# The order of VectorE's and ScalarE's work within a chunk of a linear-attention stage

**Trace summary.** How to read it: one execution, slowest core, us unless ns; L and a number is a source line. 1 busy time by engine, 2 the same in 40 slices (tenths; PEclk the granted TensorE clock), 3 DMA queues, 4 the chain that set the end, 5 groups by cost and what they waited for, 6 DMA issues and landing times.

```text
span 365.3 us, 7442 instructions
## 1 busy us (share of the span) xinstructions
PE 344.3 (94%) x3091; PEld 328.5 (90%) x3091; DVE 214.2 (59%) x376; ACT 168.6 (46%) x347; POOL 91.1 (25%) x98
## 2 busy tenths in 40 slices
PE   5888879788999999999999999899999999999996
PEld 4778778674999999999999999779999997999996
DVE  7866987355886768777475881683155308405530
ACT  2468778614447373837272562275211337521122
POOL 5973795012120202111020001746300004400000
PEclk9999999898999999999999999999999999999999
DMA  7979979821778595959594600500300120000012
GB/s 236 401 247 375 388 269 358 310 67 43 249 271 262 171 339 204 348 190 348 176 306 159 223 22 23 161 16 22 109 0 3 43 86 2 0 2 0 0 45 86
DMA packets 30533, 59.90 MB, mean 164 GB/s; under 512 B 2737, under 2 KB 18226, under 8 KB 30498
## 3 DMA queue, kind: packets, MB, share of 16 engines
q1 hardware_dynamic: 23426, 45.83, 35.6%
q10 hardware_dynamic: 5216, 7.87, 6.2%
q0 software_dynamic: 1856, 5.70, 5.2%
HBM read 48.97 MB, written 10.42 MB: 163 GB/s over the span
## 4 chain that ended last, share of the span: by engine, by line
PE 76%; ACT 9%; DVE 8%; issue 3%; DMA 2%; ACTq 0%; POOL 0%; DVEq 0%; POOLq 0%
PE bank L1315 23%; PE bank L1317 23%; PE bank L1316 23%; ACT X L1032 5%; ACT state L1040 3%; DVE scores L704 3%; PE bank L1189 2%; PE bank L1323 1%; DMA XG<-y_dram,y_pos 1%; PE bank L1460 1%; DVE state_sum L719 1%; DVE X L724 1%; PE bank L1246 1%; PE bank L1250 1%; PE bank L1258 1%
## 5 line engine op out<-in xcount | busy, mean ns | idle before, releaser
L417 DVE TENSOR_TENSOR w_l<-raw,w_h 128x1536 fp32r<-128x1536 f32 x29 | 50.4, 1758 | 9.7 <-ACT w_h L412 9.7
L412 ACT ACTIVATE w_h<-raw 128x1536 fp32r<-128x1536 f32 x32 | 47.0, 1484 | 12.8 <-DVE inv L803 7.7
L1317 PE MATMUL bank<-xT_h,w_l 128*128 128x256 f32 x186 | 52.6, 283 | 0.0
L1316 PE MATMUL bank<-xT_l,w_h 128*128 128x256 f32 x186 | 52.6, 283 | 0.0
L1315 PE MATMUL bank<-xT_h,w_h 128*128 128x256 f32 x186 | 52.6, 283 | 0.0
L1315 PE MATMUL bank<-w_h,hT_h 128*128 128x384 f32 x128 | 43.4, 339 | 0.0
L1317 PE MATMUL bank<-w_h,hT_l 128*128 128x384 f32 x128 | 42.9, 335 | 0.0
L1316 PE MATMUL bank<-w_l,hT_h 128*128 128x384 f32 x128 | 42.8, 334 | 0.0
L618 POOL DMA_INDIRECT x_in<-x_dram,inv x16 | 17.5, 1093 | 96.2 <-PE bank L1323 86.6
L1099 ACT ACTIVATE hT_h<-bank 128x512 fp32r<-128x512 f32 x28 | 16.6, 593 | 48.8 <-PE bank L1317 48.8
L1317 PEld LDWEIGHTS bank<-xT_h,w_l 128*128 128x128 f32 x186 | 35.7, 192 | 0.0
(11 more groups left out here) (213 smaller groups left out, 804.7 us busy)
## 6 DMA issues: line engine op xcount, KB each, us to landing
raw<-w SPq DMA_DIRECT2D x28, 768.0 KB, 6.5
vN<-v_tok SPq DMA_DIRECT2D x6, 576.0 KB, 6.6
rT<-r_feat SPq DMA_DIRECT2D x6, 512.0 KB, 7.0
kT<-k_feat SPq DMA_DIRECT2D x6, 512.0 KB, 8.5
kN<-k_tok SPq DMA_DIRECT2D x6, 512.0 KB, 9.3
raw<-w ACTq DMA_DIRECT2D x4, 768.0 KB, 10.4
y_dram<-y_out SPq DMA_DIRECT2D x16, 192.0 KB, 2.0
y_dram<-zero SPq DMA_DIRECT2D x1, 2496.0 KB
```

The lines of the kernel that those rows point to most:

```text
L412: nc.scalar.activation(parts[n][3], raw_of(n), ACT.Copy).then_inc(s_high, 1)
L417: eng.tensor_tensor(low, raw_of(n), high.bitcast(F32), ALU.subtract).then_inc(s_low[kind], 1)
L1316: mm(dst, left_h, right_l, start=False, stop=False)
L1317: return mm(dst, left_l, right_h, start=False, stop=(k == last_k))
```

**Timings so far.**

| | before |
|---|---|
| median of 3 runs | 373.34 us (368.5 to 377.13) |
| time of the profiled execution | 367.06 us |
| its span in the trace | 365.3 us |
| TensorE busy | 344.3 us (94%) |
| VectorE busy | 214.2 us (59%) |
| ScalarE busy | 168.6 us (46%) |
| GpSimd busy | 91.1 us (25%) |

**Task.**

```python
for t in range(S):                                  # attention
    cur = einsum('bhd,bhe->bhde', u[None] * k_t, v_t)
    y[:, :, t] = einsum('bhd,bhde->bhe', r_t, state + cur)
    state = w[None, :, :, None] * state + einsum('bhd,bhe->bhde', k_t, v_t)
x = y as (B, S, H * D)
e = argmax(x @ w_gate), or the token before's e where sigmoid(x @ w_local) >= 0.5
x = softmax(x @ w_gate)[e] * (relu(x @ w1[e]) @ w2[e])
u, v = halves of relu(x @ w_in)
out = (u * (w_spatial @ normalized(v) + b_spatial)) @ w_out
```

**Modification.** VectorE's loop takes `mask(n)` ahead of `rows_of(n - 1)`. ScalarE's loop takes `values_by_bonus(n)` ahead of `rowsT_of(n - 1)` and `state_of(n)`. No instruction and no semaphore is added or taken away.

```diff
@@ VectorE @@
             for n in range(NC):
+                mask(n)
                 if n:
                     rows_of(n - 1)
-                mask(n)
                 if (n + 1) % NCB:
                     hand_on(n)
                 bonus_of(n)
@@ ScalarE @@
             for n in range(NC):
+                values_by_bonus(n)
                 if n:
                     rowsT_of(n - 1)
                 if (n + 1) % NCB:
                     state_of(n)
-                values_by_bonus(n)
                 if n:
                     logit_of(n - 1)
```

**Forecast.** The prediction took a VectorE-ScalarE ring of 5.33 us a chunk as the bound, then TensorE's 4.5 us plus 0.4 us of handovers; 0.43 us in ten chunks, 4.3 us, gave 369.0 us, range 364 to 374.

**Effect.** The edit saved 1.4% of the run time.

The changed kernel took 362.48 us in the median of four executions (361.62 to 363.69), the kernel before 370.92 us beside it (four executions, 367.39 to 377.13). The ratio is 0.9856, with a 95% interval of 0.981 to 0.9901: the kernel is faster, by 1.0 to 1.9%. The ratio compares fast executions alone and leaves out two of the kernel before that ran over 1.5% above its fastest (373.34 and 377.13 us).

The account below looks back on a forecast made before the run.

Parts of the forecast that it names:

- its sum: Attention stage: 0.43 us gained in each of ten chunks, 4.3 us, at most 8 us if every slot reached 4.5.
- The old bound: Attention stage: masks, state sum, state scaling, values and rows wait in turn on VectorE and ScalarE, 5.33 us a chunk.
- The new floor: Attention stage after the change: 4.5 us of TensorE and 0.4 us of handovers, 4.9 us a chunk.
- An earlier demand for inputs may give back a part: Attention stage: DMA engines at 1.03 in a middle slot, so inputs demanded earlier may cost some gain; no size given.
- The way to a slower kernel: TensorE's transposes wait for rows 1.28 us later, logits for ScalarE; half exposed adds 7 us, 380 us; over 2% slower: 0.05.

**Why the prediction was right, and where its sum was wrong.**

**The main cause.** The kernel is 1.4% faster (ratio 0.9856, interval 0.981 to 0.9901) because the change opens a ring that had paced the attention stage: mask, state sum, state scaling and values, 1.28, 0.48, 1.17 and 1.81 us one behind the other on two engines, with the row addition 5.33 us a chunk. With the loads of the expert's weights moved to chunks 8 and 10 and their copies and splits behind the loop, the old order still started most masks 5.33 us apart and ended the stage at 72.53 us instead of 72.57; the new order with the same edit needed 4.41 us a chunk and stood 10.07 us ahead at the mask of chunk 10. In the kernel as changed, with the weight work in place, the profiled pair shows 2.98 us at the stage's end.

**The old bound and the direction: right.** The prediction said that the ring of two engines set the pace, that VectorE's 14.0 us of waiting for values belonged to it, and that a faster stage would move the end one for one. The waits fell to 4.0 us, and the stretch behind the stage kept its length (290.2 and 289.8 us).

**The new floor: right in TensorE's time, wrong in the handovers.** The prediction took 4.5 us of TensorE and 0.4 us of handovers, 4.9 us a chunk. In undisturbed chunks TensorE went from one chunk's transposes to the next's in 4.56 us with nothing between: products of one chunk fill the time in which another's rows are made ready. The gain there is 0.77 us a chunk, not 0.43.

**"An earlier demand for inputs may give back a part": right as a remark, without a size.** The sum had nothing for what the new order loses again, and this is where it was most wrong. The total came out near the forecast by luck, as two errors worked against each other: ten chunks at 0.77 us would be 7.7 us, and the stage of the profiled pair gained 2.98. What took the difference is in the trace, though not as an exact account:
- TensorE paused 0.80 us up to 29.25 us and 1.57 up to 61.59, and with two shorter pauses (0.19 and 0.35 us) 2.9 us in all, inside runs of products that hold no wait of the program. The loads of inputs can't explain this, as products of the same group with the same inputs ran before. What fits is the supply of instructions. The profile lists a DMA queue `q8 instruction`; it started to read 16 KB at 26.82 and at 59.35 us, 2.43 and 2.24 us before TensorE went on. In the six kernels with one swap or both there are 18 such pauses of over 0.1 us in the stage. All come after 469, 595, 719, 845 or 1095 of TensorE's products, counted from the start of the program as the trace records them, and all end 2.2 to 2.5 us after the start of such a read. The two kernels with the old order have no such pause. The places and times make it near certain that TensorE waited for its own program here; no run changed the supply, and why the read starts so late is open.
- ScalarE's high copies of 1.48 us now stand between a state and the next values. Behind the copy from 30.99 us on TensorE waited 1.1 us for ScalarE's transposed rows. With the splits behind the loop already, moving the copies there too brought the mask of chunk 10 nearer to the first by 2.5 us.
- VectorE's key product, 0.68 us alone, took 2.89 and 3.44 us behind GpSimd's splits. The prediction read VectorE's 4.99 us in such a slot and did not put it into the sum. That did little harm: with the splits behind the loop the kernel took 362.55 us against 362.48.
- For part of 34 to 42 us TensorE had a granted clock of 0.92 and then 0.66, after standing idle for 1.1 us at 33.6. Transposes to transposes took 6.13 us there. The idle time alone doesn't account for the clock: with VectorE's order alone TensorE paused 1.77 us up to 36.14 and kept 1.00.

The weights' loads matter as well: with copies and splits behind the loop, moving the loads from chunks 1 and 3 to 8 and 10 brought the mask of chunk 10 3.75 us nearer to the first. Pauses and clock differ between these two kernels too, so this isn't the price of the traffic alone.

**The way to a slower kernel: did not come.** It let TensorE wait for rows that come 1.28 us later. In the chunks with a full TensorE the rows were ready before it came to them, and up to 70 us its queue of weight loads waited 0.6 us for rows. The other half of that rival, the logits that wait for ScalarE, cost the 1.1 us at 33.6 and 0.2 us elsewhere.

**What each half gives: in part open.** With VectorE's order alone the ratio was 0.9978 (0.9941 to 1.0015), with ScalarE's alone 0.9947 (0.9906 to 0.9987). Each opens the ring, to about 4.8 and 4.4 us a chunk, but more of it is lost again, mostly at lower mean granted clocks (0.968 to 1.000 and 0.971 to 0.991, against 0.990 to 1.000 for both). Compared at the same mean granted clock, 0.99 to 0.991, the executions took about 367.6 us (before, ten), 365.6 (VectorE's half, two), 363.8 (ScalarE's half, two) and, measured on another occasion, 363.4 (both, two). By this ScalarE's order carries most of the gain at an equal clock; with two executions each this is an indication, not a proof. What makes the clock fall more often in the halves was not tried.

**The predicted time.** 369.0 us was meant against 373.34 before, a ratio of 0.988; on that base the measured ratio gives 368.0. The median itself, 362.48, lies below the stated 364, since the base was high: 23 and 13 later executions of the kernel before had medians of 367.63 and 367.54 us. Against these the change gained 5.1 us, where 4.3 had been forecast.

**What to carry to other kernels.**

Add up the ring through all engines for one step of the loop, not each engine's load: an order in which no engine is full can still be paced by four short instructions that wait for each other, and swapping two lines opens it. Before counting the gain, list what the ring's slack hides, loads in flight, copies for a later stage, the supply of TensorE's own instructions, because it can come due when the slack goes: here a floor of 4.56 us a chunk gave 2.98 us of the 7.7 that it promised. Before a pause is put down to a late input, look whether it stands at a wait of the program or inside a run of instructions without one. Work that is moved out of a loop lands somewhere: behind the loop the same splits stretched two comparisons of the routing from 0.26 us each to 3.36 and 3.49.

**What the runs showed of the hardware.**

- TensorE can run short of instructions. Its pauses inside runs of products without a wait, 0.1 to 1.8 us long, came at the same five places of the program in six kernels, about 125 products or a multiple of it apart, and each ended 2.2 to 2.5 us after the instruction queue began to read 16 KB. The link is inferred from places and times.
- Small operations suffer from the shared port in full. Two comparisons of 96 elements a partition took 3.36 and 3.49 us beside GpSimd's splits, and 0.26 and 0.25 us without them. By the Trainium skill ("SBUF — State Buffer", section "SBUF: two separate sides") the engine that comes second is held for the other's whole instruction, and a split takes 3.45 us: the trace agrees.
- A better order can be worse for TensorE's clock. The old ring left TensorE a gap of 0.69 us in nearly every chunk, and its granted clock stayed at 1.00 from 9 to 62 us. The new order leaves fewer, longer waits (0.8 to 1.6 us); the clock fell to half for 3.4 us once, and with ScalarE's half alone it was 0.50 from 38 to 46 us. With VectorE's half alone it stayed at 1.00 in spite of a pause of 1.77 us, so the length of one wait doesn't decide it. The whole time roughly follows the mean granted clock: with VectorE's half 363.7 us at 1.000, 365.5 and 365.8 at 0.991, 366.6 (median of three) at 0.986 and 368.4 at 0.981, but 367.9 at 0.976.
- Issuing a load can hold ScalarE up, and the load on the DMA engines doesn't say how long. At a DMA share of 1.02 to 1.06 one issue took 0.37 and 0.53 us (before, at 31 us), 0.37 and 0.61 (after, at 30 us), and 1.54 and 1.38 with the loads moved to chunk 8 of the changed kernel. What made these last ones long is open.
